# First pair of token tiles in a scan + two-MLP kernel: half of its block pairs in the seven-product form

**Trace summary.** How to read it: one execution, slowest core, us unless ns; L and a number is a source line. 1 busy time by engine, 2 the same in 40 slices (tenths; PEclk the granted TensorE clock), 3 DMA queues, 4 the chain that set the end, 5 groups by cost and what they waited for, 6 DMA issues and landing times.

```text
span 1002.5 us, 12390 instructions
## 1 busy us (share of the span) xinstructions
PE 996.1 (99%) x4365; PEld 820.5 (82%) x4365; DVE 816.0 (81%) x1062; ACT 619.0 (62%) x954; POOL 45.3 (5%) x69
## 2 busy tenths in 40 slices
PE   9999999999999999999999999999999999999998
PEld 6888888888888888888888888888888888888886
DVE  7565888788788788788888888889888888888785
ACT  8654645545544544556676776766676767666665
POOL 0132100000000000012210000000000000000000
PEclk9999999999999999999999999999999999999999
DMA  5402101200300300102130020010011011001001
GB/s 188 167 21 104 63 1 34 92 1 1 124 1 1 125 1 1 63 14 102 43 115 1 1 83 1 1 70 13 1 42 42 1 43 41 1 1 42 1 1 42
DMA packets 18319, 42.41 MB, mean 42 GB/s; under 512 B 1745, under 2 KB 9041, under 8 KB 18257
## 3 DMA queue, kind: packets, MB, share of 16 engines
q1 hardware_dynamic: 17968, 41.49, 11.9%
q10 hardware_dynamic: 288, 0.13, 0.0%
HBM read 29.16 MB, written 12.45 MB: 42 GB/s over the span
## 4 chain that ended last, share of the span: by engine, by line
PE 99%; DMA 0%; ACT 0%; SPq 0%; issue 0%; DVE 0%; DVEq 0%
PE y_ps L1085 17%; PE y_ps L1087 17%; PE y_ps L1086 17%; PE a_ps L1076 8%; PE a_ps L1078 8%; PE a_ps L1077 8%; PE c_ps L1078 4%; PE c_ps L1077 4%; PE c_ps L1076 4%; PE b_ps L1078 2%; PE b_ps L1077 2%; PE b_ps L1076 2%; PE a_ps L1133 1%; PE a_ps L1131 1%; PE a_ps L1132 1%; DMA f_in<-f_logitT 0%
## 5 line engine op out<-in xcount | busy, mean ns | idle before, releaser
L1085 PE MATMUL y_ps<-g_hi,w_out_hi 128*128 128x506 f32 (+1 forms) x760 | 296.5, 390 | 0.0
L1086 PE MATMUL y_ps<-g_lo,w_out_hi 128*128 128x506 f32 (+1 forms) x760 | 296.2, 390 | 0.0
L1087 PE MATMUL y_ps<-g_hi,w_out_lo 128*128 128x506 f32 (+1 forms) x760 | 296.1, 390 | 0.0
L1085 PEld LDWEIGHTS y_ps<-g_hi,w_out_hi 128*128 128x128 f32 x760 | 143.3, 189 | 31.8 <-issue 1.3
L1087 PEld LDWEIGHTS y_ps<-g_hi,w_out_lo 128*128 128x128 f32 x760 | 143.3, 189 | 29.4
L1086 PEld LDWEIGHTS y_ps<-g_lo,w_out_hi 128*128 128x128 f32 x760 | 143.3, 189 | 29.3
L541 ACT CAST g_hi<-e 128x1012 fp32r<-128x1012 f32 (+1 forms) x87 | 91.0, 1046 | 103.6 <-DVE e L867 103.6
L1077 PE MATMUL a_ps<-x_lo,w_in_hi 128*128 128x506 f32 (+1 forms) x352 | 137.2, 390 | 0.0
L1078 PE MATMUL a_ps<-x_hi,w_in_lo 128*128 128x506 f32 (+1 forms) x352 | 137.2, 390 | 0.0
L1076 PE MATMUL a_ps<-x_hi,w_in_hi 128*128 128x506 f32 (+1 forms) x352 | 137.1, 390 | 0.0
L881 DVE TENSOR_TENSOR g_lo<-e,g_hi 128x1012 fp32r<-128x1012 f32 (+1 forms) x87 | 105.4, 1212 | 5.9 <-ACT g_hi L541 1.0
(11 more groups left out here) (152 smaller groups left out, 1471.8 us busy)
## 6 DMA issues: line engine op xcount, KB each, us to landing
w_in_raw<-w_in SPq DMA_DIRECT2D x16, 256.0 KB, 3.0
mid<-result SPq DMA_DIRECT2D x8, 506.0 KB, 3.4
x_in<-mid SPq DMA_DIRECT2D x4, 1012.0 KB, 5.1
outT<-result SPq DMA_DIRECT2D x8, 506.0 KB, 3.2
f_in<-f_logitT SPq DMA_DIRECT2D x6, 506.0 KB, 4.8
x_in<-xT SPq DMA_DIRECT2D x6, 506.0 KB, 5.8
c<-w_in SPq DMA_DIRECT2D x8, 256.0 KB, 5.3
result<-w_out SPq DMA_DIRECT2D x8, 256.0 KB, 6.0
```

What stands on the lines that cost most here:

```text
L1085: nc.tensor.matmul(out, w_out_hi[:, p, at], hi, start=(p == 0 and j == 0), stop=False)
L1086: nc.tensor.matmul(out, w_out_hi[:, p, at], lo, start=False, stop=False)
L1087: last = nc.tensor.matmul(out, w_out_lo[:, p, at], hi, start=False, stop=(p == H - 1 and j == 1))
```

**Old kernel.**

| | before |
|---|---|
| median of 3 runs (lowest to highest) | 1005.3 us (1004.31 to 1005.65) |
| the profiled execution | 1004.3 us, span 1002.5 us |
| granted TensorE clock | 0.999 |
| PE (matmul) busy | 996.1 us, 99%, 4365 matmuls |
| DVE (VectorE) busy | 816.0 us, 81% |
| ACT (ScalarE) busy | 619.0 us, 62% |
| POOL (GpSimd) busy | 45.3 us, 5% |
| chain of waits that ended last | PE 99% |

**Task.**

```python
# attention stand-in: a gated scan over 6080 tokens, 256 channels
f = lower_bound + (1 - lower_bound) * sigmoid(f_logit)
h = f[t] * h + (1 - f[t]) * x[t]            # y[t] = h
# MLP 1: 256 -> 2048 -> 256, leaky slope
h = y @ w_in1;  g = max(0.01 * h, h);  z = g @ w_out1
# MLP 2: 256 -> 2048 -> 256, ELU
h = z @ w_in2;  g = where(h > 0, h, exp(min(h, 0)) - 1);  out = g @ w_out2
```

**Patch.** In the first pair of tiles, block pairs 0 to 3 stay plain (8 units instead of 16), and block pairs 4 to 7 become seven-product steps (92 steps instead of 88). For these, the x sums of the first pair are made in units 2 and 3 and split in units 3 and 4, and the weight sums of block pairs 4 to 7 come first, those of 0 to 3 after them. In these four steps the leaky slopes of the three corrected blocks are computed by ScalarE instead of VectorE. The loads of that stretch have a new order, the scan of the second pair moves later, and in all leaky steps VectorE splits the hidden blocks of the step before (`split_w`) ahead of the first add (`add11`). Cut to its core:

```diff
+    PLAIN = 4
-    LEAKY_STEPS = HALF - H
-    STEPS = 2 * HALF - H
-    UNITS = 2 * H
+    LEAKY_STEPS = HALF - PLAIN
+    STEPS = 2 * HALF - PLAIN
+    UNITS = 2 * PLAIN
+    PRELU_STEPS = H - PLAIN
...
     def pair_of(s):
-        return s // H + 1, s % H
+        return divmod(s + PLAIN, H)
...
+    def w_in_of(i):
+        return (0, (i + PLAIN) % H) if i < H else (1, i - H)
...
# SyncE
             def load_scan(r):
                 if r == 1:
-                    sp.wait_ge(x0_ready, 4)
+                    sp.wait_ge(x0_ready, 6)
...
             load_w_out(3)
-            load_a(4)
-            load_a(5)
+            load_w_in(0)
+            load_w_out(4)
+            load_w_out(5)
             load_scan(1)
-            load_w_out(4)
-            load_a(6)
-            load_w_out(5)
+            load_w_in(1)
             load_w_out(6)
-            load_w_in(0)
-            load_a(7)
             load_w_out(7)
...
# ScalarE
             def from_hidden11(s):
                 sc.wait_ge(c11_ready, s + 1)
...
+                if s < LEAKY_STEPS:
+                    nc.scalar.activation(e[:, 0, cols(s)], c[:, 0, cols(s)], ACT.Prelu, alpha=SLOPE).then_inc(leaky11, 1)
...
             def step(s):
...
-                if s >= LEAKY_STEPS:
+                if s >= LEAKY_STEPS or s < PRELU_STEPS:
                     from_hidden11(s)
                 snap5(s)
                 snap2(s)
...
             def unit_extra(i):
...
+                if i == 5:
+                    split_w_out(4)
                     tanh(1, 0)
-                if i == 4:
+                if i == 6:
                     forget1(0)
                     tanh(1, 1)
-                if i == 5:
+                if i == 7:
+                    split_w_out(5)
                     forget1(1)
...
             for i in range(UNITS):
                 unit_pre(i, 0)
                 unit_pre(i, 1)
                 unit_extra(i)
                 unit_split(i)
...
+                if i == 6:
+                    split_w_in(1)
...
# VectorE
             def extra(s):
                 r, p = pair_of(s)
...
+                if r == 0:
+                    if p == 4:
+                        scan(1, 0, 1)
...
+                    if p < 7:
+                        split_w_in(p - 2)
...
+                if r == 1 and p < 3:
+                    split_w_in(H - 3 + p)
...
             def step(s):
                 before = s - 1
                 if before >= LEAKY_STEPS:
                     act_w(before)
-                if before != 0:
                     add11(s)
-                if before >= 0:
                     split_w(before)
-                if before == 0:
+                elif before >= 0:
+                    split_w(before)
+                    add11(s)
+                else:
                     add11(s)
...
             def unit_after(i):
...
                 if i == 6:
+                    split_w_in(1)
+                    scan_input(1, 0)
+                if i == 7:
+                    split_w_out(5)
+                    scan_input(1, 1)
                     scan(1, 0, 0)
-                if i == 7:
                     scan(1, 1, 0)
...
# TensorE
             def step(s):
...
-                if r == 1:
-                    pe.wait_ge(w_in_ready, p + 1)
+                if r == 0:
+                    pe.wait_ge(w_in_ready, p - PLAIN + 1)
+                if r == 1 and p < PLAIN:
+                    pe.wait_ge(w_in_ready, H - PLAIN + p + 1)
```

More of the change, by code:

```diff
@@ L41, in bass_gated_scan__leaky_mlp__elu_mlp @@
     HALF = PAIRS * H
-    LEAKY_STEPS = HALF - H
-    STEPS = 2 * HALF - H
-    UNITS = 2 * H
+    PLAIN = 4
[3 more added lines that the diff above has]
+    PRELU_STEPS = H - PLAIN
     RING, OUT_RING = 3, 4
     X_AT = (3, 5, 6, 7)
-    LEAD = 4
     SLOPE = 0.01
@@ L55, in bass_gated_scan__leaky_mlp__elu_mlp @@
     B21, B11, T1, T2, T3, T4, B22 = range(7)
-    A21, B12 = S4, T1
+    A21 = S4
     GROUP = {B11: 1, B21: 1, T1: 2, T2: 2, B22: 3, T3: 4, T4: 4}
@@ L79, in unit, with sums_only @@
     def unit(i):
[L81 to L86, removed]
+        return divmod(i, PLAIN)
+    def w_in_of(i):
+        return (0, (i + PLAIN) % H) if i < H else (1, i - H)
+    def sums_only(i):
+        return H - PLAIN <= i < H
     def units_through(t, p):
@@ L189, in first_operand @@
         def first_operand(buf, k, t):
-            return buf[0][:, ((B21, B22), (B11, B12))[k][t], 0:N0]
+            return buf[1][:, B22, 0:N0] if (k, t) == (1, 1) else buf[0][:, ((B21, B22), (B11, None))[k][t], 0:N0]
         FIRST = [(k, t) for t in range(2) for k in range(K)]
@@ L274, in load_w_in @@
             def load_w_in(i):
-                m, p = divmod(i, H)
+                m, p = w_in_of(i)
                 if i > 0:
@@ L312, in _ @@
             load_w_out(3)
-            load_a(4)
-            load_a(5)
+            load_w_in(0)
+            load_w_out(4)
+            load_w_out(5)
             load_scan(1)
-            load_w_out(4)
-            load_a(6)
-            load_w_out(5)
+            load_w_in(1)
             load_w_out(6)
-            load_w_in(0)
-            load_a(7)
             load_w_out(7)
-            for i in range(1, H - 2):
+            for i in range(2, H - 2):
                 load_w_in(i)
@@ L372, in split_w_in @@
             def split_w_in(i):
-                p = i % H
+                p = w_in_of(i)[1]
                 sc.wait_ge(w_sum_ready, 4 * (i + 1))
-                if i >= H:
-                    sc.wait_ge(m4_done, LEAKY_STEPS - H + p + 1)
+                if not sums_only(i):
+                    if i >= H:
+                        sc.wait_ge(m4_done, LEAKY_STEPS - H + p + 1)
                     nc.scalar.copy(w_in_hi[:, p, :], w_in_raw[:, :, :].rearrange("p b c -> p (b c)")
@@ L407, in first_split, with first_t_split @@
                 nc.scalar.copy(first_operand(x_hi, k, t), first_tile(x_in, k, t)).then_inc(x0_hi_ready, 1)
+            def first_t_split(g):
+                sc.wait_ge(t_ready, g)
+                nc.scalar.copy(group_operand(x_hi, 0, g), group_source(0, g)).then_inc(x0_hi_ready, 1)
             def forget1(k):
@@ L448, in split_x @@
                     else:
-                        sc.wait_ge(t_ready, 4 * (r - 1) + (2 if g == 2 else 4))
+                        sc.wait_ge(t_ready, 4 * r + (2 if g == 2 else 4))
                 elif g in (1, 3):
@@ L452, in split_x @@
                 else:
-                    sc.wait_ge(t_ready, 4 * (r - 1) + (2 if g == 2 else 4))
-                if r == 2:
+                    sc.wait_ge(t_ready, 4 * r + (2 if g == 2 else 4))
+                if r == 1:
                     sc.wait_ge(up2_done, UNITS)
-                elif r > 2:
-                    sc.wait_ge(m4_done, H * (r - 2))
+                else:
+                    sc.wait_ge(m4_done, H * (r - 1) - PLAIN)
                 nc.scalar.copy(group_operand(x_hi, r, g), group_source(r, g)).then_inc(x_hi_ready, 1)
@@ L466, in free_c @@
                 if s == 0:
-                    sc.wait_ge(a_ready, H)
+                    sc.wait_ge(a_ready, PLAIN)
                 elif s - 1 < LEAKY_STEPS:
@@ L490, in from_hidden11 @@
                 sc.wait_ge(c11_ready, s + 1)
-                sc.wait_ge(g11_ready, s)
-                nc.scalar.activation(e[:, 0, cols(s)], c[:, 0, cols(s)], ACT.Exp).then_inc(exp11, 1)
+                if s == 0:
+                    sc.wait_ge(g0_ready, UNITS)
+                else:
+                    sc.wait_ge(g11_ready, s)
+                if s < LEAKY_STEPS:
+                    nc.scalar.activation(e[:, 0, cols(s)], c[:, 0, cols(s)], ACT.Prelu, alpha=SLOPE).then_inc(leaky11, 1)
+                else:
+                    nc.scalar.activation(e[:, 0, cols(s)], c[:, 0, cols(s)], ACT.Exp).then_inc(exp11, 1)
             def from_hidden_w(s):
@@ L496, in from_hidden_w @@
                 sc.wait_ge(c22_ready, s + 1)
-                sc.wait_ge(g_w_ready, s)
-                nc.scalar.activation(e[:, 1:3, cols(s)], c[:, 1:3, cols(s)], ACT.Exp).then_inc(exp_w, 1)
+                if s == 0:
+                    sc.wait_ge(g0_ready, UNITS)
+                else:
+                    sc.wait_ge(g_w_ready, s)
+                if s < LEAKY_STEPS:
+                    nc.scalar.activation(e[:, 1:3, cols(s)], c[:, 1:3, cols(s)], ACT.Prelu, alpha=SLOPE).then_inc(leaky_w, 1)
+                else:
+                    nc.scalar.activation(e[:, 1:3, cols(s)], c[:, 1:3, cols(s)], ACT.Exp).then_inc(exp_w, 1)
             def from_hidden21(s):
@@ L577, in copy_sums @@
             def copy_sums(r, t, k):
-                last = H * r - 1
+                last = H * (r + 1) - PLAIN - 1
+                sc.wait_ge(out_done, 4 * last + (4 if t == 0 else 3))
                 if r == 0:
-                    sc.wait_ge(down0_done, units_through(t, H - 1))
                     sc.wait_ge(w_out_ready, H)
                 else:
-                    sc.wait_ge(out_done, 4 * last + (4 if t == 0 else 3))
```

(133 more changed lines are left out.)

**Effect.** The edit hardly moved the run time (+0.49%).

| | before | after |
|---|---|---|
| median (lowest to highest) | 1005.3 us (1004.31 to 1006.18, 5 runs) | 1009.8 us (1008.7 to 1010.19, 5 runs) |
| ratio to before, 95% interval | | 1.0049 [1.0038, 1.0060] |
| profiled execution, span | 1004.3 us, 1002.5 us | 1009.8 us, 1008.0 us |
| matmuls | 4365 | 4353 |

What follows compares the result with a forecast made beforehand. TensorE was taken to bound the kernel, running without a gap at one matmul per 0.226 us. From 1005.3 us, 2.7 saved and 3.9 of new waits gave about 1006.5 us, range 1002.5 to 1009.3.

Steps and rivals of the forecast that it cites:

- its price for that wait: Step 0: TensorE wants the c_ps copy before it comes; a wait of 3 to 4 us.
- 12 matmuls fewer give 2.7 us: Four block pairs go from 24 to 21 first-layer matmuls; 12 x 0.226 = 2.7 us saved, all on the path.
- ScalarE's copy waits for VectorE's add, behind unit 7's tail: Step 0: the c_ps copy comes some 13 us after unit 7's last first-layer matmul, wanted after 9.5 us.
- the prediction's five pieces: VectorE before and at step 0: unit split 1.2, weight split 0.7, gate product 1.2, two scans 2.5, add 0.7 us.
- The order on ScalarE, which puts slopes ahead of the copy: Step 0: ScalarE copies c_ps only after slopes on the first block; it adds two passes of 0.6 us.
- Unit 7 itself is late, behind loads and weight sums: Unit 7's ScalarE work waits for weight sums 1: load landing 8.5 us after first issue, sums 3.1 us more.
- 0.5 us before the last product of step 0: Step 0: a further wait of about 0.5 us before the step's last product.
- 0 to 1 us for weight sums 6 and 7: Next pair: weights loaded only behind the first store and split one step before use; 0 to 1 us more.
- The sum, 1005.3 - 2.7 + 3.9 = 1006.5: Whole kernel: time before, less the matmuls saved, plus the new waits; about 1006.5 us.
- The 3.9 in it: Total put in for new waits: 3 to 4 and about 0.5 in step 0, 0 to 1 us in the next pair.

**Why the prediction failed.**

The main cause of the slower kernel is a wait of TensorE where the plain units of the first pair (0 to 7) turn into seven-product steps (step 0 and on). VectorE still had a gate product and two scans of the next pair to do, at the end of unit 7, before its first add of step 0. ScalarE's copy of c_ps, a bank of PSUM (where TensorE's results lie) that TensorE wanted to use again, stood behind that add. The wait took 4.3 us and, since the granted clock fell to 0.50 behind it, 2.7 us more of slow matmuls. With the gate product and the scans moved into later steps the wait and the fall were gone, and the kernel took 0.9996 [0.9987, 1.0005] of the time before in place of 1.0049.

The step of the prediction that failed is its price for that wait: it put in the idle time alone, 3 to 4 us, and nothing for the matmuls behind it. These ran at the lower clock and cost another 2.7 us.

Point by point:

- *12 matmuls fewer give 2.7 us.* Right. With both new waits taken away (gate product and scans moved, one load put ahead of a store) the kernel took 0.9980 [0.9971, 0.9989] of the time before: 2.4 us less by the medians, 1002.32 against 1004.69.
- *ScalarE's copy waits for VectorE's add, behind unit 7's tail.* Right. The copy was put 13 us behind unit 7's last first-layer matmul, with a wait of 3 to 4 us. It ended at 57.75 us, 13.8 us after TensorE went on from that matmul (43.98 us), and 4.3 us were lost. About 0.4 of the 0.8 us are VectorE's tail: it took 6.75 us (49.87 to 56.62) where the prediction's five pieces add up to 6.3. There the weight split took 0.96 us for 0.7, the gate product 1.47 for 1.2 and the two scans 2.78 for 2.5, while GpSimd was adding weights. The rest lies before the tail.
- *The order on ScalarE, which puts slopes ahead of the copy.* Only the place of the wait depends on it. With the slopes back on VectorE the copy came in time, and the kernel still took 1.0044 [1.0029, 1.0059] of the time before: a wait of 3.4 us stood ahead of the last product of step 0, which needs VectorE's adds.
- *Unit 7 itself is late, behind loads and weight sums.* It was: in the units before, ScalarE waited 3.3 us for the gate values and 1.7 us for GpSimd's sums. With the gate product and the scans moved, it still waited 3.7 and 0.5 us and TensorE did not wait in step 0, so lateness alone does not make the wait. But the copy then came only 0.6 us ahead of TensorE's need, so lateness and tail add up. What earlier loads would do alone was not tried; the sums of the first pair's x lie in the buffer that the gate values are loaded into.
- *0.5 us before the last product of step 0.* There was none, and the slow matmuls are not the reason: with TensorE's wait filled by 17 unread matmuls and the clock at 1.00, that product started 0.27 us after the matmul before it, where 0.23 is the usual distance.
- *0 to 1 us for weight sums 6 and 7.* The mechanism was right, the size 1.3 us: the load landed 4.8 us after its issue behind two stores. With that one load put ahead of the stores the wait was gone, and the kernel took 1.0031 [1.0019, 1.0042] of the time before in place of 1.0049.
- *The sum, 1005.3 - 2.7 + 3.9 = 1006.5.* Here it failed: the 2.7 us of slow matmuls are not in it. Filling the wait with 17 unread matmuls, the late load taken away in both kernels, brought 1007.77 us to 1005.73, with intervals of the ratios that just overlap. While the late load was still in place the same filling did not change the median (1.0051 against 1.0049). Its two faster executions (1008.13 and 1008.17 us) had a granted clock of 0.999, the three slower ones (1009.99 us and more) 0.997 and 0.998, so the clock most likely fell in these in spite of the filling; where is not shown.
- *The 3.9 in it.* The prediction's own terms, 3 to 4, 0.5 and 0 to 1 us, add up to 3.5 to 5.5 us, with 4.5 in the middle. With 4.5 the sum would be 1007.1 us.

With 4.3, 2.7 and 1.3 (8.3 in all) in place of 3.9 the sum is +5.6 us, and the span grew by 5.5. Of the 4.4 us between 8.3 and 3.9, the slow matmuls are 2.7. Each of the two waits was 0.8 above the middle of its estimate, the wait of 0.5 that did not come takes 0.5 off, and 0.6 is the adding-up. The measured 1009.8 us lies 0.5 us above the range.

**What to carry to other kernels.**

Before a bottleneck engine goes over to another form of the work, read what the other engines still have in their order at that point: work for a later stage, put there because there was room, stands in front of the first operation of the new form. Price a wait of several microseconds on TensorE as the wait and the slow matmuls behind it, here 4.3 and 2.7 us (the slow matmuls cost 1.4 and 1.6 us behind shorter waits in two other kernels of this case). What an edit gains can depend on another wait that is still there: filling the first wait gained nothing by the median with the late load in place and 2.0 us without it, while moving VectorE's tail gained 5.3 us with the late load in place.

**What the hardware showed.**

The granted clock fell to 0.50 after idle times of 4.1 us (the changed kernel), 3.4 us (slopes back on VectorE) and 3.0 us (one load moved). It stayed at 1.00 after the wait for the late weights, 1.1 us in the changed kernel and 1.8 us in the traced execution of the kernel with the filled wait. It did not always fall at once: after the 3.4 us the first matmuls ran at full speed (0.34 us to the second start, then four distances of about 0.23), and the slow ones (0.42) came behind them. The slow matmuls cost 2.7, 1.6 and 1.4 us, in the order of the three idle times.

VectorE and GpSimd took longer where they ran side by side. GpSimd's sum of 128x128 took 0.46 us with VectorE idle and 0.91 to 1.43 us beside unit 7's tail. There VectorE's gate product went from 1.21 to 1.47 us and the scans from 1.27 to 1.46 and 1.39. Not every instruction was slowed: the split of g_lo at 49.87 us kept its 1.21 us although GpSimd's sum from 50.20 ran beside it. The Trainium skill ("GPSIMD Engine Reference", section "8. Key points") says that GpSimd shares its SBUF interfaces with VectorE and contends with instructions that have two SBUF inputs; the trace agrees, with these prices.
